# Clustered attention, dense MLP and 8 experts on one core: expert weights split by GpSimd, experts in three fp32r passes

## What was changed

Three things are done. During attention, GpSimd splits all expert weights: SyncE loads 64 pieces of 128x1024 floats, GpSimd casts each to fp32r and subtracts to get the rest, and SyncE stores both halves (1 MB a piece) to a buffer `w_split` in device memory. The experts then make each product in three fp32r passes from a ring of two experts (8 MB each, leading part and rest), with ACT making the leading part of the activations and DVE the rest. The ring is the memory of the dense weights; GpSimd starts the first loads in the last chunk of the dense MLP as quarters of it come free. All 20 gathers are issued first, then the loads of experts 2 to 7, then all scatters.

```diff
 # attention, SyncE
+            def split_out(p, j):
+                sp.wait_ge(split_lo, PIECES * p + j + 1)
...
+                sp.dma_start(one[j // 4][:, at:at + 2 * PIECE],
+                             w_parts[j % 2][:].rearrange("p z c -> p (z c)").bitcast(F32)).then_inc(w_stored[j % 2], 16)
+            def pair(p, b, i, u):
+                if not (isinstance(p, int) and p + 2 >= NPAIR):
+                    load_qk(p + 2, b, i + 1, True)
+                for j in range(PIECES):
+                    split_out(p, j)
+                    if j + 2 < PIECES:
+                        load_w(p, j + 2)
...
+            for x in range(2):
+                sp.wait_ge(w_stored[x], 16 * NPAIR * PIECES // 2)
 # attention, GpSimd
+            def split(p, j):
+                n, x = PIECES * p + j, j % 2
+                pool.wait_ge(w_in[x], 16 * (PIECES // 2 * p + j // 2) + 16)
...
+                    pool.wait_ge(w_stored[x], 16 * (PIECES // 2 * p + j // 2))
...
+                pool.tensor_copy(w_parts[x][:, 0, :], w_raw[x][:]).then_inc(split_hi, 1)
+                pool.wait_ge(split_hi, n + 1)
...
+                pool.tensor_tensor(w_parts[x][:, 1, :], w_raw[x][:], w_parts[x][:, 0, :].bitcast(F32), ALU.subtract) \
+                    .then_inc(split_lo, 1)
...
+                for j in range(PIECES):
+                    if j == 2 and ahead:
+                        tables(p + 2, i + 1)
+                    if j == 4 and ahead:
+                        copy_q(p + 2, b, 0)
+                    if j == 6 and ahead:
+                        copy_q(p + 2, b, 1)
+                    split(p, j)
 # dense MLP, GpSimd
+            for n in range(4):
+                pool.wait_ge(x2_summed, NF * (NC - 1) + NF // 4 * (n + 1))
+                if n >= 2:
+                    pool.wait_ge(w_loaded[n % 2], 16 * (n // 2))
+                pool.dma_start(ring[:, SLOT * n:SLOT * n + SLOT], w_split[n // 2, n % 2]).then_inc(w_loaded[n % 2], 16)
 # experts, GpSimd
+            for t in range(T_MAX + 1):
+                if t >= 4:
+                    landed(t - 4)
+                pool.indirect_dma_start(xg[:, DM * t:DM * t + DM], None, x2_dram[:, :],
...
+            for e in range(RING, E):
+                for half, freed in ((0, h_ready), (1, y_ready)):
...
+                    pool.wait_ge(freed, count)
+                    own_instruction(pool)
+                    pool.wait_ge(w_loaded[half], 16 * e)
+                    at = SLOT * (2 * (e % RING) + half)
+                    pool.dma_start(ring[:, at:at + SLOT], w_split[e, half]).then_inc(w_loaded[half], 16)
...
+            for t in range(T_ALL):
+                scatter(t)
 # experts, TensorE
-                    for a in range(KD):
-                        op = pe.matmul(h_ps[half][:], xg_t[x][:, a, :],
-                                       weights[:, bass.ds(base + F2 * a + 512 * half, 512)],
-                                       start=a == 0, stop=a == KD - 1)
+                    for a in chunks:
+                        at = 2 * F2 * a + 512 * half
+                        for w, part in ((0, x_hi), (F2, x_hi), (0, x_lo)):
+                            op = pe.matmul(h_ps[half][:], part[x][:, a, :], ring[:, bass.ds(base + at + w, 512)],
...
+                up(0, range(KD)).then_inc(h_ready, 1)
...
+                up(1, range(2))
+                turn_h(0)
+                up(1, range(2, KD)).then_inc(h_ready, 1)
+                turn_x(t + 1, 1 - x)
+                pe.wait_ge(w_loaded[1], 16 * e + 16)
...
+                down(range(1))
+                turn_h(1)
+                down(range(1, 4))
+                pe.wait_ge(h_lo_done, 2 * t + 2)
+                down(range(4, KF)).then_inc(y_ready, 1)
```

More of the change, by code:

```diff
@@ L20 @@
 NPAIR = B * H // 2
+PIECES, PIECE = 8, 1024
+SLOT = 2 * PIECES // 2 * PIECE
 FAR = 2.0 ** 100
@@ L33, in two, with attention @@
     return x.rearrange("p (a c) -> p a c", a=2)
-def attention(nc, consts, q, k, v, centroids, xT):
+def attention(nc, consts, q, k, v, centroids, w1, w2, w_split, xT):
     ctx = ExitStack()
@@ L69, in attention @@
         recip_rows = [sbuf(f"recip_rows{e}", [P, S]) for e in range(2)]
+        w_raw = [sbuf(f"w_raw{x}", [P, PIECE]) for x in range(2)]
+        w_parts = [sbuf(f"w_parts{x}", [P, 2, PIECE], F32R) for x in range(2)]
         cen = sbuf("cen", [P, D])
@@ L100, in attention @@
                 "scores_ready", "s_done", "exp_done", "eps_added", "recip_done", "recip_turned",
-                "recip_copied", "pt_ready", "pt_act", "pt_dve", "pv_done", "normed", "waits_passed")]
+                "recip_copied", "pt_ready", "pt_act", "pt_dve", "pv_done", "normed", "split_hi", "split_lo",
+                "waits_passed")]
+        w_in = [sem(f"w_in{x}") for x in range(2)]
+        w_stored = [sem(f"w_stored{x}") for x in range(2)]
         q_in = [[sem(f"q_in{b}{e}") for e in range(2)] for b in range(2)]
@@ L158, in load_v, with load_w @@
                              v[b, heads].rearrange("h (p t) d -> p h (t d)", p=P)).then_inc(v_in[b], 16)
+            def load_w(p, j):
+                rows = slice(P * j, P * j + P) if j < 4 else slice(2 * P * (j - 4), 2 * P * (j - 4) + 2 * P)
+                w = w1 if j < 4 else w2
+                one = w[p] if isinstance(p, int) else w[bass.ds(p, 1)].rearrange("e d f -> (e d) f")
+                if j < 4:
+                    sp.dma_start(w_raw[j % 2][:], one[rows, :]).then_inc(w_in[j % 2], 16)
+                else:
+                    sp.dma_start(w_raw[j % 2][:].rearrange("p (i d) -> p i d", i=2),
+                                 one[rows, :].rearrange("(i p) d -> p i d", p=P)).then_inc(w_in[j % 2], 16)
+            def split_out(p, j):
+                sp.wait_ge(split_lo, PIECES * p + j + 1)
+                one = w_split[p] if isinstance(p, int) else w_split[bass.ds(p, 1)].rearrange("e h p c -> (e h) p c")
+                at = 2 * PIECE * (j % 4)
+                sp.dma_start(one[j // 4][:, at:at + 2 * PIECE],
[7 more added lines that the diff above has]
+                        load_w(p, j + 2)
+                    elif not (isinstance(p, int) and p + 1 >= NPAIR):
+                        load_w(p + 1, j + 2 - PIECES)
+                    if j == 1 and later(p, 1) and not (isinstance(p, int) and p + 1 >= NPAIR):
+                        load_v(p + 1, 1 - b, i + b, True)
+                return u
             sp.dma_start(cen[:], centroids.rearrange("h c d -> (h c) d")).then_inc(c_loaded, 16)
@@ L164, in _ @@
             load_v(1, 1, 0, False)
[L165 to L172, removed]
+            load_w(0, 0)
+            load_w(0, 1)
+            main_loop(sp, pair)
+            for x in range(2):
+                sp.wait_ge(w_stored[x], 16 * NPAIR * PIECES // 2)
         @block.gpsimd
@@ L210, in copy_q @@
                 pool.tensor_copy(q2[b][e][0:D, :], q1[b][e][0:D, :]).then_inc(q_copied, 1)
+            def split(p, j):
+                n, x = PIECES * p + j, j % 2
+                pool.wait_ge(w_in[x], 16 * (PIECES // 2 * p + j // 2) + 16)
+                own_instruction()
+                if later(n, 2):
+                    pool.wait_ge(w_stored[x], 16 * (PIECES // 2 * p + j // 2))
+                    own_instruction()
+                pool.tensor_copy(w_parts[x][:, 0, :], w_raw[x][:]).then_inc(split_hi, 1)
+                pool.wait_ge(split_hi, n + 1)
+                own_instruction()
+                pool.tensor_tensor(w_parts[x][:, 1, :], w_raw[x][:], w_parts[x][:, 0, :].bitcast(F32), ALU.subtract) \
+                    .then_inc(split_lo, 1)
             copy_q(0, 0, 0)
@@ L215, in _ @@
             copy_q(1, 1, 0)
+            tables(1, 0)
             copy_q(1, 1, 1)
             def pair(p, b, i, u):
[L219 to L224, removed]
+                ahead = not (isinstance(p, int) and p + 2 >= NPAIR)
+                for j in range(PIECES):
[6 more added lines that the diff above has]
+                    split(p, j)
                 return u
@@ L593, in _, with dense_mlp @@
             weigh_values(2 * NPAIR - 1, 1, NPAIR - 1, 1, NPAIR // 2 - 1, NT - 1)
-def dense_mlp(nc, consts, tables, made, xT, w_in, w_out, s, b, w_gate, x2_dram, logits):
+def dense_mlp(nc, consts, tables, made, ring, w_split, w_loaded, xT, w_in, w_out, s, b, w_gate, x2_dram, logits):
     identity, ones = consts
@@ L611, in sem @@
             return ctx.enter_context(nc.semaphore(name))
-        w_hi = sbuf("w_hi", [P, NF, 2, 512], F32R)
-        w_lo = sbuf("w_lo", [P, NF, 2, 512], F32R)
+        parts = ring[:].rearrange("p (f z x c) -> p z f x c", f=NF, z=2, x=2)
+        w_hi, w_lo = parts[:, 0], parts[:, 1]
         stage = sbuf("w_stage", [P, 2, 2, 512])
@@ L858 @@
 T_PAD = T_MAX + 3
-RING = 4
+RING = 2
 def routing_constants(pool, ones, tables, made):
@@ L875, in routing_constants, with experts @@
                        pattern=[[1, P]], channel_multiplier=-1).then_inc(made, 1)
-def experts(nc, consts, tables, logits, w1, w2, x2_dram, out):
```

(184 more changed lines are left out.)

22 lines of the change are left out of this document (11 added, 11 removed).

## The computation

```python
# q, k, v: (2, 8, 768, 64); centroids: (8, 16, 64)
q_assign = argmax(normalised q . normalised centroids); k_assign likewise      # 16 clusters a head
scores = where(q_assign == k_assign, q @ k.T / sqrt(64), -1e9)
attn = softmax(scores) @ v
x = attn.transpose(0, 2, 1, 3).reshape(1536, 512)
# dense: w_in (512, 2048), w_out (2048, 512)
r = maximum(x @ w_in, 0); x = (s * r * r + b) @ w_out
# experts: w_gate (512, 8), w1 (8, 512, 1024), w2 (8, 1024, 512), all float32
probs = softmax(x @ w_gate); idx = argmax
for e in range(8):
    xe = x[idx == e]
    out[idx == e] = gate_w * (maximum(xe @ w1[e], 0) @ w2[e])
```

## Where the time went without the edit

| what | value |
|---|---|
| measured time | 927.22 us |
| profiled execution: its own time / its span | 927.23 us / 925.5 us |
| TensorE busy (PE) | 840.6 us, 91% of the span |
| weight loads of TensorE (PEld) | 565.8 us |
| DVE / ACT / POOL busy | 403.7 / 332.5 / 70.5 us |
| mean granted TensorE clock | 0.961 of full speed |
| DMA | 69.20 MB, mean 75 GB/s |

### Its profile

How to read it: one execution, slowest core, us unless ns; L and a number is a source line. 1 busy time by engine, 2 the same in 40 slices (tenths; PEclk the granted TensorE clock), 3 DMA queues, 4 the chain that set the end, 5 groups by cost and what they waited for, 6 DMA issues and landing times. The chain is left out here.

```text
span 925.5 us, 11787 instructions
## 1 busy us (share of the span) xinstructions
PE 840.6 (91%) x3781; PEld 565.8 (61%) x3782; DVE 403.7 (44%) x745; ACT 332.5 (36%) x557; POOL 70.5 (8%) x159
## 2 busy tenths in 40 slices
PE   5599898988989996999999999997399999999996
PEld 4466565655656564888888888886244444444442
DVE  3566866767576766555443344334410101111110
ACT  3556656575665755443422242221011111111100
POOL 5000000000000000000000000000111212121211
PEclk9699999999999998999999999997599999999999
DMA  9501240303000004331100010003986835010100
GB/s 198 110 1 38 50 86 2 86 1 85 17 0 18 1 1 120 108 97 41 46 1 1 0 46 0 0 0 107 336 326 257 308 117 218 23 45 23 39 23 17
DMA packets 81093, 69.20 MB, mean 75 GB/s; under 512 B 53023, under 2 KB 63263, under 8 KB 81058
## 3 DMA queue, kind: packets, MB, share of 16 engines
q1 hardware_dynamic: 78338, 60.88, 21.9%
q0 software_dynamic: 2720, 7.87, 2.5%
HBM read 62.44 MB, written 7.34 MB: 75 GB/s over the span
## 5 line engine op out<-in xcount | busy, mean ns | idle before, releaser
L255 ACT ACTIVATE probs<-probs,low 128x768 f32<-128x768 f32 x96 | 90.0, 937 | 98.3 <-DVE probs L380 98.0
L519 PE MATMUL probs_turned_ps<-identity,probs 128*128 128x128 f32 x576 | 101.3, 287 | 19.5 <-DVE probs_t L387 8.9
L519 PEld LDWEIGHTS probs_turned_ps<-identity,probs 128*128 128x128 f32 x576 | 65.3, 142 | 86.5 <-issue 50.2
L1227 PE MATMUL y_ps<-weights,h_t 128*128 x256 | 114.1, 599 | 2.2 <-issue 2.2
L1209 PE MATMUL h_ps<-weights,xg_t 128*128 x256 | 114.9, 603 | 1.0 <-DVE xg_t L1156 1.0
L1165 DVE COPY h_t<-ht_ps 128x512 f32<-128x512 f32 x32 | 21.9, 685 | 214.0 <-PE ht_ps L1218 214.0
L380 DVE TENSOR_SCALAR_CACHE_REDUCE probs<-work_ps 128x768 f32<-128x768 f32 x96 | 91.6, 954 | 42.6 <-PE work_ps L459 41.2
L459 PE MATMUL work_ps<-k,q 128*128 128x384 f32 (+1 forms) x384 | 95.7, 373 | 12.1 <-ACT k L250 8.9
L719 ACT ACTIVATE act_f<-act_f,scale_bias 128x512 f32<-128x512 f32 x48 | 39.2, 816 | 165.2 <-DVE act_f L774 165.1
L1209 PEld LDWEIGHTS h_ps<-weights,xg_t 128*128 128x128 f32 x256 | 49.6, 194 | 63.5 <-issue 63.5
L459 PE MATMUL output_ps<-probs_t,v_raw 128*64 128x384 f32 x384 | 84.5, 519 | 0.0
(11 more groups left out here) (166 smaller groups left out, 1026.4 us busy)
## 6 DMA issues: line engine op xcount, KB each, us to landing
weights<-in_moe_w_dram SPq DMA_DIRECT2D x16, 2048.0 KB, 10.5
q_dup<-in_q_dram SPq DMA_DIRECT2D x32, 192.0 KB, 4.2
k_dup<-in_k_dram SPq DMA_DIRECT2D x32, 192.0 KB, 4.3
w_stage<-in_moe_w_in_dram SPq DMA_DIRECT2D x16, 256.0 KB, 2.8
w_stage<-in_moe_w_out_dram SPq DMA_DIRECT2D x16, 256.0 KB, 3.0
v_raw<-in_v_dram SPq DMA_DIRECT2D x8, 384.0 KB, 3.2
x_rows<-x SPq DMA_DIRECT2D x12, 256.0 KB, 2.4
xg<-x_rows,row_in POOLq DMA_INDIRECT x16, 3.8
```

The source lines that it names most:

```text
L255: act.activation(probs[e][:, t, :], probs[e][:, t, :], ACT.Exp, bias=low[e][:, t:t + 1], scale=-1.0, accum_out=sums[e][:, t:t + 1]).then_i ...
L519: op = pe.transpose(pt[c][:, P * t:P * t + P], probs[e][:, 3 * c + t, P * block_no:P * block_no + P], identity[:])
L1227: op = pe.matmul(y_ps[x][:], h_t[f // 4][:, f % 4, :], weights[:, bass.ds(base + W1 + DM * f, DM)], start=f == 0, stop=f == KF - 1)
```

## On the chip

The edit cost 4.7% of the run time.

The kernel after takes 969.91 us (median of 4 runs, 967.21 to 971.16) against 926.54 us for the kernel before, timed on the same chip: a ratio of 1.0469, with a 95% interval of 1.0432 to 1.0507. It is slower by 43 us, where 40 us less was forecast. The profiled execution's span is 965.4 us against 925.5 us before, so the two traces differ by 39.9 us.

| stretch | before | after | difference |
|---|---|---|---|
| start to the first pass of the dense MLP | 357.7 | 411.4 | +53.7 |
| dense MLP, first to last pass | 274.5 | 281.5 | +7.0 |
| last dense pass to the first expert product | 35.0 | 40.1 | +5.1 |
| expert products, first to last | 249.5 | 215.6 | -33.9 |
| last product to the end | 8.8 | 16.8 | +8.0 |

The account below looks back on a forecast made before the run. The prediction took TensorE's float32 products to set the pace in the experts block; 927.2 - 61 (experts) + 5 (activation splitting) + 10 (attention) + 8 (weight waits) - 2 (routing) gave 887 us, range 870 to 918.

Parts of the forecast that it names:

- attention some 10 us later: Attention block: the pieces' split, store and load, 320 to 370 us in all, end attention some 10 us later.
- The cost of the split on GpSimd: In attention, GpSimd's cast and subtraction were put at 3.3 us a piece, 210 us for 64 pieces.
- neither limit alone exceeds attention: In attention's some 345 us, neither 259 us of full DMA nor 210 us of GpSimd work is too long alone.
- The gain of the experts: Experts block: three fp32r passes (0.65 us) replace a float32 product (0.89 us), 256 times, taking away 61 us.
- The 5 us set aside for splitting the activations: Experts block: the new splitting of activations, mostly covered by products, gives back 5 us.
- Waiting for expert weights: Experts block: with 8 MB per expert (21.6 us) and a ring of two, experts with a single tile wait, together about 8 us.
- routing 2 us back: Routing: its gather no longer competes with loads, which saves 2 us.
- The named way to end slower: Attention: load, split and store over 6.5 us a piece, ending it more than 55 us late; total about 935 us; slower 0.05.

## Afterwards

### Why the prediction was wrong

The main cause of the measured outcome is the chain of the split in attention. GpSimd splits 64 pieces of expert weights through two buffers, 5.7 us a piece, so the last store was issued at 401 us of the span; the dense MLP's first pass moved from 357.7 to 411.4 us. With the split left out the kernel took 912.0 us in place of 969.9, and the dense MLP began at 355.6 us. With all transfers kept, but loads issued four pieces ahead and the subtraction cut to 8 columns, it took 915.8 us.

- **The failed step: attention some 10 us later.** The forecast named the right mechanism in the main (split, store and load of a piece follow one another in two buffers; by the trace the load goes out 0.4 us behind the store and not after it has landed) and sized it at about 5 us a piece, 320 to 370 us in all. The measured 362 us lie in that range. What was mis-sized is the term taken from it: 10 us, where the dense MLP began 53.7 us later. The range was laid against attention's 345 us as a whole. But the first piece was split only at 35 us, and attention's last product came at 350 us before the change, so all that went beyond about 315 us was late, and the last store's 5 us came on top. By its own range the term was 10 to 60 us, not 10.
- **The two stalls the forecast missed.** The pieces share SyncE with the loads of q and k. Their eight issues a pair held SyncE for 9 us (227.4 to 236.3 us), in which no store or load of a piece was issued; and TensorE waited 14.7 us for q that was loaded late, a part of the 22 us by which attention's last product came later. Both were read from the trace and not tested alone.
- **The cost of the split on GpSimd was right.** Forecast 3.3 us a piece, measured 1.05 + 2.37. The Trainium skill's GPSIMD Engine Reference, section 3.1, gives 4497 ns for an addition of two tensors of 2048 columns, hence an estimate of 2.25 us for 1024; the trace's 2.37 us for a subtraction agrees within 6%.
- **The idea that neither limit alone exceeds attention was right, and misled.** GpSimd was busy for 219 us with the pieces, and with the subtraction cut short and loads four pieces ahead the pieces took 310 us, at 363 GB/s from 200 to 340 us. Neither alone made the 362 us. With the subtraction cut short alone the pieces took 323 us, with loads four pieces ahead alone 337 us, always with the same bytes.
- **The gain of the experts: 61 us less 5 forecast, some 44 measured.** A tile takes 12.7 us in place of 15.5. Both prices of a product were misread. A pass of 128x128x512 takes 0.232 us (21 in 4.88 us), where 0.216 was read from a window of the dense MLP. That window's count of 1044 holds 135 small products and transposes as well; single passes there start 0.227 to 0.230 us apart. Times 3 passes and 256 products, the misread is 12 us. A float32 product takes 0.86 us (8 in 6.87 us, as 16 half products), where 0.89 was read from the summed busy times of records that overlap: 7 us more. The 5 us set aside for splitting the activations were not needed: beside its products a tile takes 1.6 us in place of 1.8.
- **Waiting for expert weights: 8 us forecast, 11 measured.** Three tiles that should have taken 38.2 us took 49.2 us (from 759.9 to 809.1 us). TensorE waited 9.0 us for slots of the ring; after the second wait, of 2.8 us, the granted clock from 784.3 to 788.0 us was 0.54 of full speed, mostly the lower of its two levels (1.2 of 2.4 GHz), which makes most of the rest.
- **Not foreseen: the ends of two blocks.** The scatters wait behind the last weight load. That makes 8 us: with 11 of them moved forward the kernel took 961.7 us in place of 969.9. And the forecast gave routing 2 us back, but it lost 5: the stores of the dense result are held up by the 4 MB load started just before them. SyncE waited 14.3 us for them, 2.3 us before the change. The Trainium skill's DMA: Bandwidth & Descriptors, section "Issuing engines are not separate DMA queues", says that DMAs issued from different engines run on the same 16 engines and interleave; the trace agrees, with 14.3 us for 256 KB stores that SyncE issued beside a load that GpSimd issued. That this delay is the load's was read from the trace and not tested alone.
- **The named way to end slower** was a chain of over 6.5 us a piece, ending attention 55 us late. It was put at 935 us with a chance of 0.05. It came about at 5.7 us a piece already, because that reckoning too leaves out the start: 64 times 6.5 us are 416 us, 58 more than the 358 us at which the dense MLP began before the change, without the 35 us before the first split. The rest up to 970 us are the smaller gain of the experts, the ends of the two blocks, and a dense MLP that took 7 us longer.

### What to carry to other kernels

Background work has to be laid against the end of the work it hides behind, with its start and its last store counted, and against its chain and not only against each engine's busy time: two buffers, whose next split waited for a store to be issued and a load to land, left both GpSimd (nearly a third idle) and the DMA engines (311 GB/s, where 363 were reached) short of their limit, and cost 54 us where the main gain was 34. When a shared issuing engine and one program order carry both the background work and the loads that the main work needs, each holds up the other; the same holds for small stores or scatters placed behind multi-megabyte loads. A rate of matmuls should be read from the starts of single passes, not from a count in a window that mixes sizes, nor from busy times of records that overlap.

### What the runs showed of the hardware

The same fp32r passes became a little slower in the new kernels. In a window of the dense MLP without any DMA or GpSimd work (575 to 600 us of the kernel after) six of them start within 1.40 us, 0.233 us apart, in place of 0.227 to 0.230 (the median length is 0.393 to 0.395 us in place of 0.389), and the dense MLP needs 281.5 us from first to last pass in place of 274.5; without the split it was 280.8 us, so the split's traffic in attention is not the cause. The changed layout of the weights in memory is a candidate that was not tried alone.

A 4 MB load issued by GpSimd landed after 12.5 us when alone, and after 19 us where another was in flight, at 428 to 438 GB/s together. In attention, with stores and loads mixed, the most that a long window showed was 363 GB/s, at a DMA share of 1.00.

GpSimd's work and the traffic did not slow the other engines' single operations: DVE's costliest kind in attention took 0.953 us in place of 0.954, and ACT's 0.937 us in both kernels, while from 40 to 350 us GpSimd was busy for 62% of the time at a DMA share of 0.91 (4% and 0.15 before).
